# Where two groups of loads and the last block's stores stand in the DMA queue of a three-stage kernel

**Profile.** One profiled execution on the slowest core, in us unless ns is written; L12 is line 12 of the kernel. 1 busy time (PEld: TensorE's weight loads), 2 busy tenths in 40 slices (PEclk: granted clock), 3 DMA queues, 4 the chain that ended last, 5 costly groups with the idle time before them and its releaser, 6 DMA issues. The chain is left out here.

```text
span 2030.0 us, 26814 instructions
## 1 busy us (share of the span) xinstructions
PE 1911.1 (94%) x7866; PEld 1300.2 (64%) x7866; DVE 1760.4 (87%) x2375; ACT 1643.7 (81%) x2424; POOL 1670.3 (82%) x1130
## 2 busy tenths in 40 slices
PE   6988789999799999999999999999999999999997
PEld 3544457777466666666666666666666666666664
DVE  4755479999689999999999999999999999999997
ACT  1322245555489999999999999999999999999998
POOL 4654234444289999999999999999999999999997
PEclk8998989999899999999999999999999999999999
DMA  7888899999601111111111111111111111111100
GB/s 188 280 266 274 264 230 249 243 243 245 163 18 33 33 33 37 33 33 33 33 37 46 40 37 33 33 33 33 33 33 33 33 33 33 33 33 33 37 9 13
DMA packets 77100, 181.82 MB, mean 90 GB/s; under 512 B 15533, under 2 KB 19525, under 8 KB 74069
## 3 DMA queue, kind: packets, MB, share of 16 engines
q1 hardware_dynamic: 76957, 180.14, 32.5%
HBM read 108.36 MB, written 71.76 MB: 89 GB/s over the span
## 5 line engine op out<-in xcount | busy, mean ns | idle before, releaser
L693 POOL TENSOR_TENSOR den<-slope,mag 128x832 f32<-128x832 f32 x480 | 950.7, 1981 | 0.0
L929 PE MATMUL acc_p<-g_s,w_out_k 128*128 128x416 f32 x1920 | 767.2, 522 | 44.1 <-DVE g_s L846 23.3
L813 DVE SCALAR_TENSOR_TENSOR num<-square,level,h_p 128x832 f32<-128x832 f32 x480 | 517.8, 1079 | 83.3 <-ACT square L724 41.3
L685 POOL TENSOR_SCALAR slope<-mag,den_c 128x832 f32<-128x832 f32 x480 | 503.5, 1049 | 61.7 <-DVE mag L808 45.9
L846 DVE SCALAR_TENSOR_TENSOR g_s<-num,ratio,r_p 128x832 f32<-128x832 f32 x480 | 517.8, 1079 | 12.6 <-ACT r_p L740 4.6
L929 PEld LDWEIGHTS acc_p<-g_s,w_out_k 128*128 128x128 f32 x1920 | 341.4, 189 | 290.6 <-issue 183.7
L724 ACT ACTIVATE square<-h_p,centre 128x832 f32<-128x832 f32 x480 | 469.3, 978 | 36.3 <-DVE mag L808 32.8
L918 PE MATMUL h_p<-xy_hi,w_lo 128*128 128x416 f32 x960 | 456.9, 476 | 5.4 <-DVE num L813 2.9
L733 ACT ACTIVATE den<-den 128x832 f32<-128x832 f32 x480 | 441.4, 920 | 1.7 <-POOL den L693 1.5
L740 ACT ACTIVATE r_p<-den 128x832 f32<-128x832 f32 x480 | 427.0, 890 | 0.9 <-DVE g_s L846 0.7
L918 PE MATMUL h_p<-xy_lo,w_hi 128*128 128x416 f32 x960 | 338.0, 352 | 0.0
(11 more groups left out here) (76 smaller groups left out, 2079.9 us busy)
## 6 DMA issues: line engine op xcount, KB each, us to landing
bent<-bent_s SPq DMA_DIRECT2D x30, 1152.0 KB, 11.7
bin_s<-bent SPq DMA_DIRECT2D x23, 1440.0 KB, 10.6
x_s<-in_x SPq DMA_DIRECT2D x59, 416.0 KB
vin_s<-back SPq DMA_DIRECT2D x29, 768.0 KB, 5.8
back<-back_s SPq DMA_DIRECT2D x23, 960.0 KB, 11.7
v_s<-in_v SPq DMA_DIRECT2D x30, 416.0 KB
out<-o_s SPq DMA_DIRECT2D x60, 208.0 KB
merged_s<-table_merged SPq DMA_DIRECT2D x24, 225.0 KB, 3.6
```

The lines of the kernel that those rows point to most:

```text
L685: nc.gpsimd.tensor_scalar(slope[:, q % DEEP], mag[:, q % DEEP], den_c[:, 1:2], den_c[:, 0:1], ALU.mult, ALU.add).then_inc(slope_done, 1)
L693: nc.gpsimd.tensor_tensor(den[:, q % DEEP], slope[:, q % DEEP], mag[:, q % DEEP], ALU.mult).then_inc(den_done, 1)
L813: nc.vector.scalar_tensor_tensor(out=num[:, q % NUMS], in0=square[:, q % SQUARES], scalar=level[:], in1=h_p[:, q % 2, :, 0:TOK], op0=ALU.a ...
L929: mm = nc.tensor.matmul(acc_p[:, 0:TOK], w_out_k[:, ft], g_s[:, q % DEEP, t], start=(ft == 0), stop=(ft == FT - 1))
```

**Starting point.**

| what | value |
|---|---|
| median of 3 runs | 2034.07 us (2028.21 to 2035.5) |
| profiled execution | 2031.74 us, span 2030.0 us |
| busy share of the span | PE 94%, DVE 87%, ACT 81%, POOL 82% |
| first stage's last copy out of PSUM starts | 243.98 us |
| second stage's first load is issued | 252.24 us |
| third stage's first load is issued | 540.74 us |
| one store to `bent` (two pairs), 1152.0 KB | 11.7 us to landing, median |
| one load of `bin_s`, 1440.0 KB | 10.6 us to landing, median |
| one store to `back`, 960.0 KB | 11.7 us to landing, median |
| `w_in` 1024.0 KB, issued at 258.08 us | 14.9 us to landing |
| `w_out`, issued at 258.71 us | 19.7 us to landing |
| tables `spread` and `turn_j` | 168.8 KB and 135.0 KB |

**Task.**

```python
# x, v: (2, 12480, 128); pos_emb: (12480, 64); w1: (64, 64); w2: (64, 128)
h = (np.maximum(pos_emb @ w1, 0.0) @ w2) * np.exp(-0.01 * pos)[:, None]
u = x * v
y = irfft(rfft(u, n=2*S, axis=1) * rfft(h, n=2*S, axis=0), n=2*S, axis=1)[:, :S]
t = (x * y).reshape(24960, 128)
# w_in: (128, 2048); w_out: (2048, 128); a: (4,); b: (2,)
h = t @ w_in
P = a[0] + a[1]*h + a[2]*h**2 + a[3]*h**3
Q = 1.0 + abs(b[0])*abs(h) + abs(b[1])*h**2
out = (P / (Q + 1e-6)) @ w_out
```

**Change tried.** In the first stage the last block is taken out of the loop of stores. The two tables are issued first, and the last block is then stored in four stores of one pair each, on a semaphore of its own. In the second stage the five loads that the third stage needs (`coef`, `den_raw`, `unfold`, `w_in`, `w_out`) move from behind the load of block 1 to the pass of the loop in which no `bin_s` block is left to load (pass 21 of 23), ahead of that pass's store.

```diff
-            bent_out = sems("bent_out", SLOTS * 2)
+            bent_out, last_bent = sems("bent_out", SLOTS * 2), sem("last_bent")
...
-                for b in range(-LEAD_MAKE, FOLDS):
+                for b in range(-LEAD_MAKE, FOLDS - 1):
...
                 for dst, src in ((spread_s, tab["spread"]), (turn_j, tab["turn_j"])):
                     sp.dma_start(dst[:], src).then_inc(spread_in, 16)
+                for i in range(JB):
+                    n = (FOLDS - 1) * JB + i
+                    sp.wait_ge(plus_out, n + 1)
+                    sp.wait_ge(minus_out, n + 1)
+                    sp.dma_start(bent_halves[:, :, n, :], bent_s[:, (FOLDS - 1) % SLOTS, :, i].rearrange("p h c f -> p h (c f)")
+                                 ).then_inc(last_bent, 16)
                 for s in range(SLOTS):
                     for half in range(2):
-                        sp.wait_ge(bent_out[s * 2 + half], 16 * len(range(s, FOLDS, SLOTS)))
+                        sp.wait_ge(bent_out[s * 2 + half], 16 * len(range(s, FOLDS - 1, SLOTS)))
+                sp.wait_ge(last_bent, 16 * JB)
...
-                for dst, src in ((coef, a.rearrange("(o n) -> o n", o=1).to_broadcast([128, 4])),
-                                 (den_raw, b.rearrange("(o n) -> o n", o=1).to_broadcast([128, 2])),
-                                 (unfold_s, tab["unfold"]), (w_in_s, w_in),
-                                 (w_out_s, w_out.rearrange("(t p) d -> p t d", p=128))):
-                    sp.dma_start(dst[:], src).then_inc(later_in, 16)
...
                     if blk + AHEAD < K_BLOCKS:
                         load_merged(blk + AHEAD)
                         load_bin(blk + AHEAD)
+                    if blk + AHEAD == K_BLOCKS:
+                        for dst, src in ((coef, a.rearrange("(o n) -> o n", o=1).to_broadcast([128, 4])),
+                                         (den_raw, b.rearrange("(o n) -> o n", o=1).to_broadcast([128, 2])),
+                                         (unfold_s, tab["unfold"]), (w_in_s, w_in),
+                                         (w_out_s, w_out.rearrange("(t p) d -> p t d", p=128))):
+                            sp.dma_start(dst[:], src).then_inc(later_in, 16)
                     store(blk)
```

**After the run.** New time over old: 0.9972, so close to no change.

| | median | runs | ratio to before (95% interval) |
|---|---|---|---|
| before | 2034.07 us | 20 | |
| changed | 2028.93 us | 20 | 0.9972 (0.9959 to 0.9986) |
| changed, timed a second time | 2031.16 us | 12 | 0.9977 (0.996 to 0.9993) |

The second series has its own runs of the kernel before, with a median of 2037.27 us. The ratio 0.9972 of 2034.07 us is a gain of 5.7 us, with an interval of 2.8 to 8.3 us; the two medians by themselves are 5.1 us apart. The profiled execution took 2023.88 us, its span is 2022.1 us.

A forecast was written before the change was run, and what follows sets the result against it. Bound by transfers at the first stage's end and the second's first eight frequencies, by DVE in the second's rest; 3 + 2.7 + 0.8 - 0.5 = 6 us of 2034 gave 2028 us, range 2021.5 to 2033.5.

The forecast's parts named there:

- the first stage's end: After the first stage's last copy: only one pair, 576 KB, still moves, saving 3 us of the 4.1.
- the second stage's start: First eight frequencies of the second stage: shorter PE waits for loads, 2.7 us from block 2 and 0.8 us from block 1.
- The wait for block 2: Second stage's start: block 2's load is issued 7 us earlier, so PE's 2.74 us wait should vanish, a 2.7 us gain.
- The wait for block 1: Second stage's start: PE's 3.03 us wait stays nearly whole if the queue works in order; 0.8 us gain counted.
- The load of block 1 was ahead of the weights, so order protects it: Second stage's start: block 1's load was issued before the weights, so in-order work keeps its 3.03 us wait nearly whole.
- The weights near the end: Second stage's end: weights land some 10 us before their split; block 21's store behind them delays DVE, 0.5 us lost.
- The strongest way to the slower side: Second stage's end: last load and block 23 3 us late, final stores 2 us late, giving 2036 us; slower at 4%.

**Why the prediction was right in its total and wrong in its terms.**

The forecast was 2028 us, a gain of 6 us made of four terms. The measured ratio of 0.9972 is a gain of 5.7 us. But two terms were mis-sized in opposite directions: the first stage's end by 2.5 us too much, the second stage's start by 1.8 us too little. That the total came out so close is luck in part.

The main cause of the measured outcome: 2.1 MB of weights for the third stage no longer go through the queue while the second stage waits for its first blocks, and the load of block 2 is no longer issued behind them. Before, one issue on SyncE's queue stood for 7.36 us and block 2's load went out 21.09 us after the stage's first load; with the weights moved it went out after 14.43 us. With the weights moved alone the ratio was 0.9968 (0.9956 to 0.9979), with the stores changed alone 0.999 (0.9979 to 1.0001). In the traces, the second stage's start-up, from its first load until two blocks are through, took 41.25 us on average in three profiles with the weights in front (the kernel before twice, 39.97 and 41.85, and the one with only the stores changed, 41.93) and 35.90 us in four with the weights late (only the weights moved, 37.21; the changed kernel twice, 36.20 and 35.30; and a version with the tables earlier still, 34.90): 5.3 us. The two groups do not overlap, but their nearest members are only 2.8 us apart, so the 5.3 us are rough. With the weights in front but behind block 2's load, the start-up was 34.57 us and the steady part after it 1.9 us longer than with the weights late; both together took 4.4 us less than with the weights ahead of that load and 0.6 us more than with them late. So most of the cost lies in their place ahead of that load. Of the 5.3 us, 2.9 us arose in block 2 and 2.7 us in block 1, whose load was ahead of the weights; the stretch before the first `y_lo` took 0.2 us more.

Point by point:

- *The first stage's end gives 3 us.* This step failed; it gave 0.5 us. From the start of the last copy to the second stage's first load, the old stores took 8.26, 8.26 and 8.25 us, the new ones 7.49, 7.88, 8.21 and 7.51. The prediction took it that with stores of one pair only the last pair, 0.59 MB, and a remnant of the one before are moved after the last copy. In the changed kernel 1.33 and 1.44 MB remained, against 1.51 before. The copies make a pair of 0.59 MB every 2.58 us (229 GB/s), the queue moved 287 GB/s in the 9 us before the last copy's end, so a backlog melts by only 0.5 us with each pair; two pairs of block 13 issued at once and the tables behind them had put some 5 us of work into it just ahead of the last block. The tables went from behind the last store to ahead of it, but stayed in the same backlog. With the tables a block earlier and block 13 stored by pairs too, 0.93 MB remained and the stretch fell to 6.20 us.
- *The wait for block 2, 2.7 us, vanishes.* Right: PE waited 2.74, 1.98 and 1.60 us for it in the three profiles with the weights in front, and not at all in the others. The four `y_lo` steps that this wait falls in took 13.69 us on average (13.80, 14.64, 12.62) with the weights in front and 10.79 us in every other profile: 2.9 us. In the profile with the wait of 1.98 us, 1.6 us of that is not wait: the clock granted in the 4.5 us behind it was 0.62 of full.
- *The wait for block 1 gives 0.8 us.* Too small. The wait itself shrank by 1.0 us on average, from 3.37 (3.03, 4.52, 2.56) to 2.38 (1.87, 3.02, 2.57, 2.06), near the term. But the first four frequencies, from `y_lo` to `y_lo`, went from 16.89 us (15.63, 18.52, 16.53) to 14.23 us (14.58, 15.60, 13.64, 13.09), 2.7 us less. The rest, 1.7 us, is PE's clock. Less its wait, the stretch took 11.0 to 11.1 us in the profiles in which the granted clock stayed full for 4.5 us behind the wait, 12.6 to 12.7 us where it was 0.62 of full on average, and 14.0 us where it was 0.50, the lower of its two levels (1.2 GHz), throughout. It fell in all three profiles with the weights in front (0.62, 0.50, 0.50), in two of the four with them late (0.62, 0.62), and not in the one with them behind block 2. The length of the wait alone does not settle it: behind 1.87 us the clock was lower, behind 2.57 us it was full, behind 2.56 us in another kernel it was lower. How much of the 2.7 us belongs to the change, and how much to scatter over so few profiles, stays open.
- *The load of block 1 was ahead of the weights, so order protects it.* Mostly. It let PE go on 17.92 to 19.84 us after the first load with the weights in front, and 17.31 to 18.37 us with them late, 0.8 us apart on average. The Trainium skill, "DMA: Bandwidth & Descriptors", section "Queues, rings and completion order", says that on each DMA engine descriptors are consumed in ring order, but that completion is not first in, first out for an issuing engine. The trace fits the order: the load behind the weights was issued 7 us later than with the weights late, while PE could go on with the one ahead of them under 1 us later on average.
- *The weights near the end cost 0.5 us.* About right: the steady part rose by 0.4 us (232.10 to 232.49), and the last block took 16.40 us with the weights late as with them early. The 17.79 us of the changed kernel's first profile look like a cost of the late weights, but the kernel before showed 17.88 us too in its second profile. The weights landed earlier than forecast: `w_in` 16 us before its split began (issued at 500.56 us, 12.0 us to landing, split at 528.85 us), where 10 us were expected.

The terms as measured, 0.5 + 5.3 - 0.4 us, sum to 5.4 us, close to the timed 5.7 us. The strongest way to the slower side, in which the last loads and stores come 3 us late for the weights, did not come about: from 500 us to the second stage's end no engine of the changed kernel waited for a DMA, nor did DVE for the store of block 21.

The two first profiles differ by 7.9 us. Of that, 5 us are scatter of the first stage. The first stage's last copy started anywhere from 238.93 to 250.54 us over eight profiles, at 243.98 and 250.54 us in two of the kernel before and at 238.93 and 243.50 us in two of the changed one. The 250.54 and 243.50 us are of one chip; four other kernels on a second chip lay between 241.34 and 244.25 us. The last copies repeat exactly, 20.63 to 20.65 us for the last eight steps in each of the eight profiles, so the scatter arises before them, where the code is the same. It goes with waits for loads: between 60 and 223 us DVE waited 30.5, 33.8 and 41.1 us for the loads of `v` in profiles whose last copy started at 238.93, 243.98 and 250.54 us. Read from one pair of profiles, this would have been taken for the change's largest gain.

**What to carry to other kernels.**

On one queue whose loads are issued in program order, a bulk load that nobody needs yet costs what the next urgent load loses by standing behind it: put it behind the loads of the start-up, and look at how long the issue itself takes (7 us here), which is a sign that the queue has no room. Cutting the last store in two helps little while the queue still holds a backlog (0.5 us here, where 3 us were forecast); compare the rate at which pieces are made with the rate at which they drain, and count the bytes that are still moved after the last piece is ready. And before a difference between two profiles is read as a gain, see in which stretch it arises, and whether the code is the same there.

**What the runs showed of the hardware that was not expected.**

- An issue on SyncE's queue can hold up the issuer for long: behind the weights in front, the next one took 7.36, 8.34 and 7.15 us in three profiles, and with the weights late 0.33 us in all four (1.13 us in the kernel with the weights behind block 2). Whether it is the bytes pending or the number of their pieces that held it up, no run here separates.
- The first stage, in which DVE waited 30.5 to 41.1 us for the loads of `v`, scatters: its last copy started between 238.93 and 250.54 us, while the second stage, bound by DVE, repeats its steady part within 0.6 us in seven of the eight profiles.
- PE's granted clock fell to its lower level near the second stage's end in three of eight profiles (0.60 of full on average over 4 us in a second profile of the kernel before, 0.72 in a second one of the changed kernel, and once in the first of the changed kernel), after the same idle gaps of 0.7 and 1.1 us ahead of it as in profiles where it did not fall. It cost 1.4 to 1.5 us. What decides it was not found. The same holds behind the wait for block 1: there the lower clock cost 1.6 us where it was 0.62 of full over 4.5 us, and 3.0 us where it was 0.50.
